# Rounding the wide layer's high parts on GpSimd instead of loading them a second time

## The diff under test

The raw piece is loaded once. GpSimd rounds it into the fp32r tile with `tensor_copy` and subtracts the result from it, 512 columns at a time. There are sixteen pieces of 0.5 MB in place of eight of 1 MB. Two are begun ahead of the first split, and each later load is issued two pieces ahead of its split, after `s_og` has reached n + 3. The load of `wout_hi` after attention stays as it was.

```diff
-        s_stage = sem("s_stage")
+        AHEAD = 2
+        s_stage = [sem(f"s_stage{i}") for i in range(AHEAD + 1)]
+        s_cast = sem("s_cast")
-        PART = 2048
+        PART = 1024
...
-            for i in range(NPART):
-                pool.wait_ge(s_og, i + 2)
-                pool.dma_start(stage[:, i * PART:(i + 1) * PART], w_in[i * P:(i + 1) * P, :]).then_inc(s_stage, 16)
-                pool.dma_start(win_hi[:, i, :], w_in[i * P:(i + 1) * P, :]).then_inc(s_hi, 16)
-                pool.wait_ge(s_og, i + 3)
-                pool.wait_ge(s_stage, 16 * (i + 1))
-                pool.wait_ge(s_hi, 16 * (i + 1))
-                subtract(low_in, high_in[:, i * PART:(i + 1) * PART], i * PART)
-            for i in range(NPART):
-                cols = slice(i * PART, (i + 1) * PART)
-                part = rows[:, i * per:(i + 1) * per, :]
-                pool.wait_ge(s_og, NPART + i + 2)
-                pool.wait_ge(s_lo, (NPART + i) * CUTS)
-                pool.dma_start(stage[:, cols].rearrange("p (c f) -> p c f", f=DM), part).then_inc(s_restage, 16)
-                pool.dma_start(high.rearrange("p (c f) -> p c f", f=DM), part).then_inc(s_part, 16)
-                pool.wait_ge(s_og, NPART + i + 3)
-                pool.wait_ge(s_restage, 16 * (i + 1))
-                pool.wait_ge(s_part, 16 * (i + 1))
-                subtract(stage_lo, high, i * PART)
-                pool.wait_ge(s_lo, (NPART + i + 1) * CUTS)
-                pool.dma_start(wout_lo_dram[:, cols], stage_lo[:, cols].bitcast(F32)).then_inc(s_kept, 16)
+            def load(n):
+                cols = slice(n % NPART * PART, (n % NPART + 1) * PART)
+                if n < NPART:
+                    c, half = n // 2, n % 2
+                    pool.dma_start(stage[:, cols], w_in[c * P:(c + 1) * P, half * PART:(half + 1) * PART]).then_inc(s_stage[n % (AHEAD + 1)], 16)
+                else:
+                    pool.wait_ge(s_lo, (n - NPART + 1) * CUTS)
+                    i = n - NPART
+                    pool.dma_start(stage[:, cols].rearrange("p (c f) -> p c f", f=DM), rows[:, i * per:(i + 1) * per, :])\
+                        .then_inc(s_stage[n % (AHEAD + 1)], 16)
+
+            def split(n):
+                first = n % NPART * PART
+                hi, lo = (high_in, low_in) if n < NPART else (high, stage_lo)
+                pool.wait_ge(s_stage[n % (AHEAD + 1)], 16 * (n // (AHEAD + 1) + 1))
+                for c in range(CUTS):
+                    cut = slice(first + c * CUT, first + (c + 1) * CUT)
+                    part = cut if n < NPART else slice(c * CUT, (c + 1) * CUT)
+                    if n > NPART:
+                        pool.wait_ge(s_lo, n * CUTS)
+                    nc.gpsimd.tensor_copy(hi[:, part], stage[:, cut]).then_inc(s_cast, 1)
+                    pool.wait_ge(s_cast, n * CUTS + c + 1)
+                    nc.gpsimd.tensor_tensor(lo[:, cut], stage[:, cut], hi[:, part].bitcast(F32), ALU.subtract).then_inc(s_lo, 1)
+                if n >= NPART:
+                    pool.wait_ge(s_lo, (n + 1) * CUTS)
+                    pool.dma_start(wout_lo_dram[:, first:first + PART], stage_lo[:, first:first + PART].bitcast(F32))\
+                        .then_inc(s_kept, 16)
+
+            for n in range(AHEAD):
+                pool.wait_ge(s_og, 2)
+                load(n)
+            for n in range(2 * NPART):
+                if n + AHEAD < 2 * NPART:
+                    pool.wait_ge(s_og, n + 3)
+                    load(n + AHEAD)
+                split(n)
...
-            pe.wait_ge(s_hi, 16 * (NPART + 1))
+            pe.wait_ge(s_cast, NPART * CUTS)
+            pe.wait_ge(s_hi, 16)
```

More of the change, by code:

```diff
@@ L1048, in first_round_pe @@
             list_members(pe, 0)
-        s_stage = sem("s_stage")
+        AHEAD = 2
+        s_stage = [sem(f"s_stage{i}") for i in range(AHEAD + 1)]
+        s_cast = sem("s_cast")
         s_hi = sem("s_hi")
         s_lo = sem("s_lo")
-        s_restage = sem("s_restage")
-        s_part = sem("s_part")
         s_kept = sem("s_kept")
         s_back = sem("s_back")
-        PART = 2048
+        PART = 1024
         NPART = 4 * FF // PART
@@ L1074, in split_pool @@
             per = PART // DM
-            high = h_hi[:, :, :].rearrange("p c f -> p (c f)")[:, 0:PART]
+            high = h_hi[:, :, :].rearrange("p c f -> p (c f)")
             low_in = win_lo[:, :, :].rearrange("p c f -> p (c f)")
             high_in = win_hi[:, :, :].rearrange("p c f -> p (c f)")
[L1079 to L1083, removed]
```

## The program it belongs to

```python
def reference(...):
    attn_out = _attn_ref(...)          # B=4, H=8, 512 local + 32 global tokens, D=64
    x = attn_out.transpose(0, 2, 1, 3).reshape(B * S, H * D)     # 2304 x 512
    x = _moe_ref(x, w_gate, w1, w2)    # 8 experts, capacity 288: relu(x @ w1[e]) @ w2[e]
    return _moe2_ref(x, w_in, w_out, a, b)

def _moe2_ref(x, w_in, w_out, a, b):
    h = x @ w_in
    h2 = h * h
    h3 = h2 * h
    P = a[0] + a[1] * h + a[2] * h2 + a[3] * h3
    Q = 1.0 + np.abs(b[0]) * np.abs(h) + np.abs(b[1]) * h2
    g = P / (Q + 1e-06)
    return (g @ w_out).astype(np.float32)
```

## Baseline

| | before |
|---|---|
| time, median of 3 (lowest, highest) | 1001.28 us (1001.23, 1002.03) |
| profiled execution: time, span | 1001.13 us, 999.4 us |
| PE busy | 868.3 us (87%) |
| DVE busy | 766.3 us (77%) |
| ACT busy | 497.8 us (50%) |
| POOL busy | 145.5 us (15%) |
| moved by GpSimd's DMA queue (q0) | 34.14 MB, 11.0% of 16 engines' span |
| moved by the other queue (q1) | 58.51 MB, 20.5% |

### Its profile

The page is one execution under the profiler, slowest core; times in us unless marked ns, Lnnn a source line. Parts: engine busy times, 40 slices in busy tenths (PEclk is TensorE's granted clock), DMA queues, the critical chain, the costliest instruction groups (busy, mean ns, idle before and its releaser), DMA issues.

```text
span 999.4 us, 22703 instructions
## 1 busy us (share of the span) xinstructions
PE 868.3 (87%) x7892; PEld 797.6 (80%) x7892; DVE 766.3 (77%) x2146; ACT 497.8 (50%) x1092; POOL 145.5 (15%) x150
## 2 busy tenths in 40 slices
PE   5988697973389999899999989998999999899994
PEld 3776576752378988898899889898988988899894
DVE  4766565656487988898798889879987988897583
ACT  4666565640224742672375257337633742673562
POOL 2233442000101010102010210201020111102001
PEclk9999998995599999999999999999999999999998
DMA  5788987419422012303200330131032002302000
GB/s 103 193 260 242 245 253 215 111 52 319 125 85 90 19 31 81 102 0 106 84 22 1 105 103 4 60 103 50 0 106 85 22 26 80 106 0 86 22 1 23
DMA packets 119087, 93.05 MB, mean 93 GB/s; under 512 B 77072, under 2 KB 101648, under 8 KB 117392
## 3 DMA queue, kind: packets, MB, share of 16 engines
q1 hardware_dynamic: 101824, 58.51, 20.5%
q0 software_dynamic: 17232, 34.14, 11.0%
HBM read 79.47 MB, written 13.11 MB: 93 GB/s over the span
## 4 chain that ended last, share of the span: by engine, by line
PE 54%; DVE 22%; issue 7%; ACT 6%; DMA 6%; SPq 4%; POOL 1%; DVEq 0%; ACTq 0%; POOLq 0%
PE pS L1280 11%; PE pS L1282 9%; PE pS L1281 9%; DVE den L1558 2%; PE pT L1280 2%; PE pO L1013 2%; PE pT L1281 2%; PE pT L1282 2%; DVE num L1572 2%; PE pS L376 2%; DVE num L1574 2%; DVE g_lo L1551 2%; DVE ge L879 2%; DMA kqgn<-in_q_g 1%; PE pO L396 1%
## 5 line engine op out<-in xcount | busy, mean ns | idle before, releaser
L1280 PE MATMUL pS<-x_hi,win_hi 128*128 128x272 f32 x512 | 150.2, 293 | 5.3 <-DVE num L1564 4.5
L1282 PE MATMUL pS<-x_hi,win_lo 128*128 128x272 f32 x512 | 148.4, 290 | 0.0
L1281 PE MATMUL pS<-x_lo,win_hi 128*128 128x272 f32 x512 | 147.8, 289 | 0.0
L1280 PEld LDWEIGHTS pS<-x_hi,win_hi 128*128 128x128 f32 x512 | 96.5, 188 | 8.6 <-DVE num L1564 6.2
L1706 POOL DMA_INDIRECT out<-orow,number x32 | 44.1, 1379 | 372.5 <-DVE orow L1670 365.2
L1281 PEld LDWEIGHTS pS<-x_lo,win_hi 128*128 128x128 f32 x512 | 96.6, 189 | 0.0
L1282 PEld LDWEIGHTS pS<-x_hi,win_lo 128*128 128x128 f32 x512 | 96.4, 188 | 0.0
L1280 PE MATMUL pT<-g_hi,wout_hi 128*128 128x272 f32 x256 | 76.2, 298 | 22.0 <-DVE g_lo L1551 18.5
L1280 PE MATMUL pS<-x_hi,w_hi 128*128 128x272 f32 x256 | 82.2, 321 | 6.0 <-DVE orow L1670 6.0
L1280 PE MATMUL pS<-h_hi,w_hi 128*128 128x272 f32 x256 | 79.0, 309 | 0.7 <-DVE w_lo L1537 0.7
L1681 POOL DMA_INDIRECT xrow<-x_rows,number_next x32 | 39.5, 1234 | 273.9 <-DVE number_next L986 237.3
(11 more groups left out here) (251 smaller groups left out, 2625.6 us busy)
## 6 DMA issues: line engine op xcount, KB each, us to landing
w_raw<-in_moe_w SPq DMA_DIRECT2D x64, 512.0 KB, 4.1
kn<-in_k_l SPq DMA_DIRECT2D x32, 128.0 KB, 3.2
qn<-in_q_l SPq DMA_DIRECT2D x32, 128.0 KB, 3.7
vn<-in_v_l SPq DMA_DIRECT2D x16, 256.0 KB, 3.2
x_rows<-o_sb SPq DMA_DIRECT2D x16, 256.0 KB, 3.1
stage<-in_moe_w_in POOLq DMA_DIRECT2D x4, 1024.0 KB, 6.0
win_hi<-in_moe_w_in POOLq DMA_DIRECT2D x4, 1024.0 KB, 8.6
stage<-in_moe_w_out POOLq DMA_DIRECT2D x4, 1024.0 KB, 8.9
```

What stands on the lines that cost most here:

```text
L1280: nc.tensor.matmul(dst, hi, x_hi, start=start, stop=False)
L1281: nc.tensor.matmul(dst, hi, x_lo, start=False, stop=False)
L1282: return nc.tensor.matmul(dst, lo, x_hi, start=False, stop=stop)
```

## Timing with the edit

Faster: a run takes 1.1% less time than it did.

| | before | after |
|---|---|---|
| time, median (lowest, highest) | 1001.25 us (999.59, 1002.03), 4 runs | 988.63 us (987.85, 990.45), 4 runs |
| ratio to before, 95% interval | | 0.9885 (0.9857 to 0.9913) |
| profiled execution: time, span | 1001.13 us, 999.4 us | 990.45 us, 988.5 us |
| POOL busy | 145.5 us | 168.6 us |
| DVE busy | 766.3 us | 776.7 us |

The change makes the kernel 1.2% faster. The profiled execution is the slowest of the four, so the two spans differ by 10.9 us and the medians by 12.6 us.

What follows compares the result with a forecast made beforehand. Up to about 228 us it took attention's chain of waits through TensorE, VectorE and short DMA waits as the bound, with about 16 us lost to late loads; 1001.3 - 14 + 0.5 = 987.8 us, range 983 to 996.

Steps and rivals of the forecast that it cites:

- The mechanism: Attention up to about 228 us: late loads cost about 16 us; one load fewer and even spreading bring 14 back.
- about 16 us of loss from pair lengths: Attention, pair 2 to pair 12: ten pairs took 133.8 us instead of 117.8, lost to late loads.
- the removed bytes and the spreading: GpSimd's queue in attention: second load of 8.4 MB gone, the rest spread over all pairs, 0.5 MB at a time.
- The copy's price: GpSimd, splitting pieces: a rounding copy of 512 columns takes 0.63 us, so a piece takes 5.0 us.
- the splits' length: GpSimd, end of attention: three pieces split in 15.6 us after the last gate, to 227.2, against VectorE's routing at 229.
- The slower case: Last three pieces: six copies at 3.5 us delay routing some 16 us, about 1004; chance of a slower kernel 0.03.
- the sixteenth global result: End of attention: the event the last load waits for, at 211.6 us, before three pieces are split.
- No cost for VectorE: VectorE in attention: GpSimd's added work costs nothing; the pair with subtractions at 139 was as long as one without.
- a later fetch of the low parts: After attention: last low parts load back 2 to 3 us later, mostly hidden behind routing; 0.5 us charged.

## Afterwards

### Why the prediction was right, and which step of it failed

The forecast was 987.8 us in a range of 983 to 996, and the kernel took 988.63 us. The mechanism held; that the number came so near is partly luck. The profiled executions show about 1.9 us more won in attention than was forecast and 1.5 us more lost behind it, and these cancel.

**The main cause.** Attention waited for its own small loads because GpSimd's background transfers were released in bursts: 2 MB for each piece, and a store of 1 MB between the pieces of `w_out`, all between 32 and 165 us. Between 75 and 150 us the DMA engines were 85 to 92% busy, at 242 to 253 GB/s. Afterwards they were 59 to 66% busy there, and the sixteen pairs ran nearly free of waits: from the output scaling of the first to that of the last the kernel took 174.3 us instead of 190.2. That is 15.9 us. The prediction read about 16 us of loss from pair lengths (11.8 us undisturbed against 133.8 us for ten) and expected 14 of them back; this step held, a little too cautious.

**What brought it back.** The prediction named the removed bytes and the spreading together and did not part them. They largely replace each other. With the second load removed but the eight old pieces kept, the kernel took 991.9 us and the pairs 179.0 us. With both loads kept but spread in sixteen pieces it took 993.2 us and the pairs 179.7 us. In that second kernel all pairs from pair 3 on ran at 11.8 us with 34 MB on GpSimd's queue; it lost 5.8 us once, in pairs 1 and 2, where 3 MB were released within 12.8 us. So the 8.4 MB as such are not what costs, but how they are bunched. Removing the load makes each load burst half as large, and the finer pieces halve it again. When the start of the kernel with both loads was softened, 2.5 of its 5.4 us went and the rest moved to pairs 3 and 4, where 2 MB came within 5 us.

**What sets the price of one burst stays open.** Its size alone doesn't. In the kernel before, the first 2 MB, at 32 us, lengthened pair 2 by 0.2 us, and the fourth, at 77 us, fell in a pair that grew by 1.5. Three times it issued 3 MB within some 2 us, a store and two loads. The first (107 us) was followed by a pair of 17.8 us and the third (144 us) by one of 17.0, but the second by two of 11.8. The store of the second, ahead of its two loads:

```profile
126.83 0.57 POOL L1105 DMA_DIRECT2D wout_low<-stage_lo  x1 [0.30 <-POOL stage_lo L1082]
```

Where in the pair a burst meets attention's loads is a possible reason that no run tested; only for an even 1 MB per pair were two phases compared, and both were free.

**The copy's price and the splits' length.** The prediction took 0.63 us for a copy of 512 columns, from another one-input operation; it measured 0.60 to 0.63 us. It put the splits of the last three pieces at 15.6 us after the last gate; they took 14.1 us. The slower case, a copy of 3.5 us, for which it gave no row, did not come. Two of its readings were off without entering the sum: GpSimd's queue moves 20.97 MB between 25 and 215 us before the change, not 25, and the DMA engines were 72% busy from 25 to 50 us, not 80 to 92%. The gate it calls the sixteenth global result is the result of the fifteenth pair, as the count starts one ahead; the time it took, 211.6 us, was right.

**No cost for VectorE: this step failed.** It rested on a pair with subtractions that was as long as one without. In fact some VectorE operations that read only SBUF stand until a running GpSimd operation ends: a `tensor_scalar` of 8 columns took 0.97 us in the mean instead of 0.34. The trace before had this already, with 0.17 us in most pairs and 1.18 and 1.21 us in two that had a subtraction beside it. In the pairs it was mostly hidden; pairs 8 to 12 grew from 11.77 to between 11.79 and 11.89 us, 0.3 us in all, and the same pairs without GpSimd copies, with both loads spread out, kept 11.78. At the end of attention it cost 0.9 us in the first profile and nothing in the second, by when exactly the subtraction began.

**The end was mis-sized.** The prediction asked only whether the last split would end before routing, found that it just fits, and charged 0.5 us for a later fetch of the low parts. The split did end in time, and the fetch was issued 0.2 us after the last logits were copied, as before. Yet the stretch from the last output scaling to routing took 13.9 us instead of 11.9 (13.1 in a second profile of the same kernel). In the first profile the last global result was stored 0.9 us later after the scaling, behind the held sum of 64 columns (1.32 us instead of 0.23); in the second it was not later. In both it took 6.5 us instead of 5.3 from that store to the first transpose of the global rows, beside GpSimd's stores. With the last pieces split one or two pairs earlier the stretch was 11.9 us again; the time, 988.3 us, is too close to the change's to show it.

**What stays open.** From routing to the end the profiled executions took between 770.3 and 773.2 us, with 770.3 before and 771.9 after. The kernel with the last pieces earlier had 770.3, the change's second profile 773.2, with the same code there, so this is scatter between executions, and not put down to the change. In the first profile after, the last 30 us or so, cut in two, ran at a granted clock of 0.94 and 0.72, where before had 1.00 and 0.78; what lowered it is not shown. With the 1.4 us ahead of the first output scaling, which also differ between executions of the same code (28.4 and 27.4 us with the change), this is why the profiled spans differ by only 10.9 us.

### What to carry to other kernels

Read what a background stream costs from the length of a repeated step with and without it, and then ask how much it releases at once, not only how much it moves: a megabyte per 11.8 us step was free here, while three megabytes within 13 us cost 3 to 6 us at the start of attention in three kernels. The same amount at another moment can cost nothing, so look at several bursts before giving one a price. Count what is loaded ahead at the start as a burst too: two pieces with two loads each cost 5.8 us there, and two with one load each nothing. When work is spread up to the last step, look at the serial tail behind it: ending in time is not enough if it shares ports and DMA engines with that tail.

### What the runs showed of the hardware that was not expected

- A short VectorE operation from SBUF to SBUF can be held for the whole of a GpSimd operation: with the change 8 columns took up to 1.28 us and 64 columns 1.32 us, both beside subtractions of 1.26 to 1.30 us on GpSimd. It can be held for more than one: in the kernel with both loads gated at the pair's end, 8 columns took 1.65 us (204.35 to 206.00), until the second of two subtractions issued back to back (203.47 to 205.97) had ended. Operations that read PSUM beside them kept their times (0.423 before and 0.422 us after in the mean for the masked maximum).
- DMA engines at 80 to 82% mean busy share, 202 to 206 GB/s, made no pair wait when the load was even (75 to 150 us, both loads in sixteen pieces), and neither did 90% and 250 GB/s in the same kernel from 150 to 175 us. Before, at 85 to 92% and 242 to 253 GB/s, the five pairs from 76.3 to 144.0 us took 67.7 us instead of 58.9, and the loss of each lay between 0 and 6.1 us. The mean share alone doesn't tell whether attention waits.
- Where within the pair an even megabyte was released, about 4 us earlier or later, made no difference to the pair: 11.77 to 11.78 us both ways.
